# Queries and keys turned on VectorE from 32-wide blocks, a ring of single products, and other sizes for the second half

## The chip, the cores and the metric

The kernel runs on one core of a Trainium2 chip. Its time is the device time of one execution in microseconds; the median of three runs is given. One profiled execution gives the trace.

## The reference

Three stages follow each other. First attention over 8 batches, 8 heads, 576 rows and 64 dimensions, with keys and values averaged over 8 neighbouring rows, so 72 keys:

```python
k_p = k.reshape(B, H, Sp, pool, D).mean(axis=3)      # pool = 8, Sp = 72
v_p = v.reshape(B, H, Sp, pool, D).mean(axis=3)
scores = scale * np.matmul(q, k_p.transpose(0, 1, 3, 2))
scores = scores - np.max(scores, axis=-1, keepdims=True)
attn = np.exp(scores)
attn = attn / (np.sum(attn, axis=-1, keepdims=True) + 1e-09)
x = np.matmul(attn, v_p)                             # then 4608 tokens x 512
h = x @ w_in                                         # 512 -> 2048
y = np.maximum(0.01 * h, h) @ w_out1                 # 2048 -> 512
out = ((y @ w1) * (y @ w2)) @ w3 @ w_out2            # 512 -> 1024 -> 1024 -> 512
```

## The kernel before, in words

Every large float32 product is made of three products of halves of the numbers: high by high, high by low, low by high (`high_low`, L619). w3 and w_out2 are multiplied once (the folds), so the last stage needs one matrix.

**Start.** A plan written out by hand (`start_plan`) sets the order on all engines: folds of w3 and w_out2, and in between the attention of head pairs 0 to 4 (`EARLY` = 5). POOL splits the weights of the first network into high and low.

**Main loop.** 9 tiles of 512 tokens, 16 steps each. In step s TensorE makes the first layer of the next step (`first`, 12 products of 512 columns) and then the second layer of this one (`second`, 12 products). Between them ScalarE copies h (`step`), VectorE takes the maximum (`leaky`, L1172), ScalarE copies the high part, VectorE makes the low part (`low_of_g`, L1167), for which `second` waits. One head pair of attention is spread over four steps of the tiles 0 to 6, 27 pairs in all: in the first of them TensorE turns the queries and the pooled keys (`qk`: six transposes at L637, one at L639), ScalarE (`copy_qk`) and VectorE (`copy_q`, L1099) copy them out of PSUM, VectorE sums the values (`pool_values`, L1093), TensorE makes the scores (`scores`, L650) and VectorE shifts them (L1106, L1108). In the second VectorE normalizes, in the second and third it turns the probabilities in blocks of 32 (`turn_probs`, L1141), in the third it sums the keys of the next pair (`pool_keys`, L1085). In the fourth TensorE multiplies by the values (`pv`, L679), and ScalarE and VectorE copy x (`copy_x`, L1148).

```python
dve.tensor_reduce(k_sum[:, :].rearrange("p (h d) -> p h d", h=2), raw_k[:, :, :].rearrange("p h (j d) -> p h d j", d=D),
                  AX_X, ALU.add).then_inc(keys_pooled, 1)
```

SP issues the loads of the next pair in one order: keys (one transfer, 72 partitions with 2 runs of 2 KB), queries (two transfers of 96 partitions with 6 runs of 64 numbers), values, then the store of x.

In the tiles 0 to 3 POOL also prepares the sums of blocks of w1 and w2 for the second half (`prep`, 16 blocks), waiting for TensorE ahead of each (L347).

**Second half.** y @ w1 and y @ w2 are multiplied in a scheme with seven products of blocks (`MADE`) in place of eight. Tokens go in five pairs of blocks (`BLOCKS`), 512 columns for the first pair and 448 for the other four; a pair has two halves of four groups, a group seven products of blocks of six matmuls each (`block`, L776). The weights come through a ring of five slots, each with all seven sums for one half of the depth (896 KB), and SP loads two when a group is done. After four groups the rows of the output are made (`rows`, L797), in blocks of 128 tokens. The first two row blocks are begun before the fourth group's product is split. ScalarE copies the rows of the first half and VectorE adds those of the second, and both make high and low of the next pair's y meanwhile.

Of the kernel before, what the change touches and what calls it, by code (L numbers as in the profile page):

```python
# [31 lines left out]
F32 = mybir.dt.float32  # L32
# [5 lines left out]
P = 128  # L38
# [8 lines left out]
def build(nc, q, k, v, w_in, w_out1, w1, w2, w3, w_out2, out):  # L47
# [19 lines left out]
    RING = 5  # L67

    BLOCKS = [NT] + [448] * 4
# [11 lines left out]
    q_v = q.rearrange("b h (u p) d -> b h p u d", p=96)  # L81
    w_in_v = w_in.rearrange("(k p) f -> p k f", p=P)
# [8 lines left out]
    wc_dram = nc.dram_tensor("w1_w2_sums_scratch", (STEPS2, 2, P, 1792), F32).ap()  # L91
    wfs_dram = nc.dram_tensor("w3_w_out_split_scratch", (STEPS2, P, 2, DM), F32).ap()

    with ExitStack() as ctx:
# [22 lines left out]
        ring = fr[:, 18432:27392].rearrange("p (c r i m) -> p c r i m", c=RING, r=2, i=7)  # L117
# [10 lines left out]
        raw_q = att[0:ROWS, 0:768].rearrange("p (u d) -> p u d", u=U)  # L128
        raw_k = att[0:SP, 768:1792].rearrange("p (h n) -> p h n", h=2)
# [47 lines left out]
        values_in = sem("values_in")  # L177
        keys_pooled = sem("keys_pooled")
# [136 lines left out]
        BEFORE = {0: "qk"}  # L315
# [6 lines left out]
        def _(pool):  # L322
# [19 lines left out]
            def prep(n):  # L342
# [11 lines left out]
                if n:  # L354
                    pool.wait_ge(prep_stored, DMA * n)
# [5 lines left out]
                pool.dma_start(wc_dram[f, j], staged.bitcast(F32).rearrange("p r n -> p (r n)")  # L361
                               ).then_inc(prep_stored, DMA)

            def split_wf(f):
# [6 lines left out]
                pool.wait_ge(prep_stored, DMA * 2 * STEPS2)  # L371
# [75 lines left out]
        def _(sp):  # L447
# [23 lines left out]

            def load_next_values(n, b, i):
                sp.wait_ge(values_pooled, n + 1)
                load_heads(v_v, raw_v, b, i, values_in)

            def load_next_pair(n, b, i):

                load_next_keys(n, b, i)
                load_next_values(n, b, i)
# [36 lines left out]
            for what, n, *more in start_plan():  # L516
# [6 lines left out]
                if what == "qk":  # L523
# [56 lines left out]
            sp.wait_ge(prep_stored, DMA * 2 * STEPS2)  # L580
# [3 lines left out]
            for n in range(RING):  # L584
                sp.wait_ge(g_used, last + 10 + n)
                load_ring(n)
            store_tile(TILES - 1, y_rows(TILES - 1))
            sp.wait_ge(io_stored, BASE + 4 * DMA * TILES)
            for pair in range(len(BLOCKS)):
                for half in range(2):  # L590
                    for f in range(4):
                        group = STEPS2 * pair + 4 * half + f
                        sp.wait_ge(block_done, made(group, 6))
                        for n in (2 * group + RING, 2 * group + RING + 1):
                            if n < 2 * GROUPS:
                                load_ring(n)
# [16 lines left out]
        def _(pe):  # L613
# [28 lines left out]
            def scores(n):  # L642


                pe.wait_ge(qk_copied, n + 1)
                pe.wait_ge(q_copied, n + 1)
                for u in range(U):
                    for h in range(2):
                        dims = slice(h * D, (h + 1) * D)
                        last = pe.matmul(ps[0:ROWS, SECOND + h, u * SP:(u + 1) * SP],  # L650
                                         q_t[dims, u * ROWS:(u + 1) * ROWS], k_t[dims, :],
# [96 lines left out]
            def block(n, i):  # L748

                pair, size = n // STEPS2, BLOCKS[n // STEPS2]  # L750
                s_, m_, role = MADE[i]
                if i == 0:
                    for j in range(2):
                        pe.wait_ge(ring_in[(2 * n + j) % RING], DMA * ((2 * n + j) // RING + 1))
# [17 lines left out]
                for j in range(2):  # L772
                    sh, sl = (ring[:, (2 * n + j) % RING, r, s_, :] for r in range(2))
# [563 lines left out]
```

## Time and profile before

| What | us |
|---|---|
| median of 3 runs (1517.09 to 1518.74) | 1517.47 |
| profiled execution, its own time | 1519.7 |
| its span | 1518.0 |
| TensorE busy in the span | 1500.5 |
| VectorE busy | 906.4 |
| ScalarE busy | 447.6 |
| POOL busy | 270.0 |

The granted TensorE clock is 1.000 over the whole span. TensorE's busy time is from records whose ends are modelled, so the spacing of its products, in the chain of work, says more than their own durations. The main loop lasts to about 967 us, the second half from there to the end.

### The profile page before, as it was taken

The page shows a single profiled execution, that of the slowest core. Times are in us where ns is not written, and L with a number is a line of the kernel's source. Part 1 is how long each engine was busy: PE and PEld are TensorE (multiplying, and loading weights), DVE is VectorE, ACT ScalarE, POOL GpSimd, SP SyncE. Part 2 cuts the span into 40 slices and gives each one's busy share as a digit, 9 for nine tenths or more (in the row PEclk, how much of TensorE's full clock was granted, in tenths as well). Part 3 has the DMA queues.
Part 4 walks back from the last instruction along what each step waited for, and adds up shares of the span by engine and source line. Part 5 has one row for each costly group of instructions (what it writes and reads, how often), then busy time and mean ns, then how long its engine had stood idle before and what let it go on. Part 6 is the DMA issues. An engine that isn't in the chain of part 4 may idle for free.

```text
span 1518.0 us, 20865 instructions
## 1 busy us (share of the span) xinstructions
PE 1500.5 (99%) x7564; PEld 1239.3 (82%) x7564; DVE 906.4 (60%) x1356; ACT 447.6 (29%) x831; POOL 270.0 (18%) x290
## 2 busy tenths in 40 slices
PE   7999999999999999999999999999999999999999
PEld 5777778787777787877788888888889889888987
DVE  5777888887878888878752233433533524525423
ACT  4422322322323223223222222322222323223221
POOL 2688344052210110200000010001002010020000
PEclk9999999999999999999999999999999999999999
DMA  6664453344331423332111021464375466547532
GB/s 197 200 180 140 133 152 124 106 136 145 96 111 59 138 66 102 116 98 65 40 37 56 0 84 41 155 252 164 142 297 201 173 223 232 208 156 277 221 124 102
DMA packets 101533, 210.57 MB, mean 139 GB/s; under 512 B 45152, under 2 KB 49248, under 8 KB 101472
## 3 DMA queue, kind: packets, MB, share of 16 engines
q1 hardware_dynamic: 93024, 176.18, 34.2%
q0 software_dynamic: 8448, 33.56, 6.5%
q8 instruction: 39, 0.64, 0.2%
q14 instruction: 22, 0.18, 0.0%
HBM read 161.48 MB, written 48.23 MB: 138 GB/s over the span
## 4 chain that ended last, share of the span: by engine, by line
PE 89%; DVE 5%; issue 2%; DMA 2%; ACT 1%; SPq 0%; POOL 0%; DVEq 0%; ACTq 0%
PE ps L619 48%; PE ps L776 23%; PE ps L797 13%; PE ps L679 2%; PE ps L650 2%; DVE att L1141 1%; PE ps L637 1%; DVE ps L1172 1%; DMA att<-in_q 1%; ACT fr L879 1%; DVE att L1106 1%; DVE ps L1115 1%; DMA io<-in_moe_w 1%; DMA io<-in_moe_w_out 0%; DVE att L1108 0%
## 5 line engine op out<-in xcount | busy, mean ns | idle before, releaser
L619 PE MATMUL ps<-fr 128*128 128x512 f32 x3648 | 862.8, 394 | 2.7 <-DVE fr L1181 1.4
L619 PEld LDWEIGHTS ps<-fr 128*128 128x128 f32 x3648 | 676.5, 188 | 159.5 <-issue 14.0
L776 PE MATMUL ps<-fr 128*128 128x448 f32 (+1 forms) x1680 | 351.9, 370 | 0.0
L776 PEld LDWEIGHTS ps<-fr 128*128 128x128 f32 x1680 | 315.5, 188 | 33.8
L797 PE MATMUL ps<-fr 128*128 128x512 f32 x864 | 199.4, 389 | 0.0
L797 PEld LDWEIGHTS ps<-fr 128*128 128x128 f32 x864 | 162.2, 188 | 33.2
L1172 DVE TENSOR_TENSOR ps<-g,ps 128x512 f32<-128x512 f32 x144 | 99.8, 693 | 134.5 <-ACT g L879 133.0
L879 ACT ACTIVATE att<-ps 128x448 f32<-128x448 f32 (+4 forms) x237 | 103.4, 458 | 250.5 <-PE ps L776 131.9
L879 ACT ACTIVATE g<-ps 128x512 f32<-128x512 f32 x152 | 90.7, 597 | 276.4 <-PE ps L619 272.4
L879 ACT ACTIVATE fr<-ps 128x512 fp32r<-128x512 f32 (+1 forms) x168 | 97.3, 586 | 194.5 <-DVE ps L1172 180.8
L1167 DVE TENSOR_TENSOR fr<-ps,fr 128x512 fp32r<-128x512 f32 x144 | 99.5, 691 | 85.6 <-ACT fr L879 85.6
L1141 DVE STREAM_TRANSPOSE att<-att 32x384 f32<-32x384 f32 x243 | 137.8, 567 | 3.4
L388 POOL TENSOR_TENSOR att<-fr 128x896 f32<-128x896 f32 (+1 forms) x5 | 10.8, 2170 | 667.1 <-DMA fr<-y_scratch 667.1
L879 ACT ACTIVATE fr<-att 128x448 fp32r<-128x448 f32 (+3 forms) x100 | 65.6, 663 | 177.7 <-DVE att L1281 133.9
L1276 DVE TENSOR_TENSOR att<-att,ps 128x448 f32<-128x448 f32 (+1 forms) x40 | 25.4, 634 | 102.8 <-PE ps L776 102.8
L1264 DVE TENSOR_TENSOR fr<-att,fr 128x448 fp32r<-128x448 f32 (+1 forms) x80 | 51.1, 639 | 52.4 <-ACT fr L879 52.4
L1273 DVE TENSOR_TENSOR att<-att,ps 128x448 f32<-128x448 f32 (+1 forms) x40 | 25.2, 629 | 94.6 <-PE ps L776 94.6
L1085 DVE TENSOR_REDUCE att<-att 72x128 f32<-72x1024 f32 x32 | 62.0, 1939 | 5.2 <-DMA att<-in_k 2.7
L1093 DVE TENSOR_REDUCE att<-att 72x128 f32<-72x1024 f32 x32 | 63.2, 1976 | 0.0
L892 ACT ACTIVATE ps<-att 96x432 f32<-96x432 f32 x64 | 34.0, 532 | 85.4 <-DVE att L1108 85.4
L650 PEld LDWEIGHTS ps<-att 64*96 64x96 f32 x768 | 36.1, 165 | 12.5 <-issue 10.9
L1115 DVE TENSOR_REDUCE ps<-ps 96x12 f32<-96x864 f32 (+1 forms) x37 | 34.7, 937 | 16.1 <-ACT ps L892 16.1
(69 smaller groups left out, 843.5 us busy)
## 6 DMA issues: line engine op xcount, KB each, us to landing
fr<-w_w_sums_scratch SPq DMA_DIRECT2D x80, 896.0 KB, 4.8
fr<-w_w_out_split_scratch SPq DMA_DIRECT2D x40, 512.0 KB, 7.4
w_w_sums_scratch<-fr POOLq DMA_DIRECT2D x16, 896.0 KB, 4.1
att<-in_k SPq DMA_DIRECT2D x32, 288.0 KB
att<-in_q SPq DMA_DIRECT2D x64, 144.0 KB, 3.6
att<-in_v SPq DMA_DIRECT2D x32, 288.0 KB
y_scratch<-io SPq DMA_DIRECT2D x36, 256.0 KB, 2.3
io<-x_scratch SPq DMA_DIRECT2D x8, 1024.0 KB, 5.2
```

The lines of the kernel that those rows point to most:

```text
L619: last = pe.matmul(dst, s_, m_, start=start and j == 0 and e == 0, stop=stop and j == len(terms) - 1 and e == 2)
L650: last = pe.matmul(ps[0:ROWS, SECOND + h, u * SP:(u + 1) * SP], q_t[dims, u * ROWS:(u + 1) * ROWS], k_t[dims, :], start=True, stop=True)
L776: done = pe.matmul(dst, st, mv, start=i < 3 and j == 0 and e == 0, stop=j == 1 and e == 2, skip_group_check=True)
L797: done = pe.matmul(ps[:, n % 4, :], st, mv, start=f == 0 and e == 0, stop=f == 3 and e == 2, skip_group_check=True)
L879: return act.activation(dst, src, ACT.Copy, scale=scale)
L1085: dve.tensor_reduce(k_sum[:, :].rearrange("p (h d) -> p h d", h=2), raw_k[:, :, :].rearrange("p h (j d) -> p h d j", d=D), AX_X, ALU.add). ...
L1093: dve.tensor_reduce(v_sum[:, :, :], raw_v[:, :, :].rearrange("p h (j d) -> p h d j", d=D), AX_X, ALU.add).then_inc(values_pooled, 1)
L1115: dve.tensor_reduce(power_sums[:, heads.start * U:heads.stop * U].rearrange("p (h u) -> p h u", u=U), powers[:, heads], AX_X, ALU.add).the ...
L1141: last = dve.transpose(dst[keys, :, rows], src[rows, :, keys])
L1167: dve.tensor_tensor(g_l[:, b, :], ps[:, FIRST + b, :], g_h[:, b, :], ALU.subtract).then_inc(g_low, 1)
L1172: dve.tensor_tensor(ps[:, FIRST + b, :], g[:, b, :], ps[:, FIRST + b, :], ALU.max).then_inc(g_ready, 1)
L1264: dve.tensor_tensor(low, sums[:, (n % 2, 2 + n % 2)[t], 0:size], high, ALU.subtract).then_inc(prod_low, 1)
```

## The change

From pair 5 on the queries and keys no longer pass through TensorE. The loads bring them in blocks of 32 dimensions: partition p of a block of 32 partitions holds 18 runs of 32 numbers of the queries, and for the keys 24 of each 32 partitions hold 24 runs of 32. VectorE sums the keys in this layout (`pool_blocks`, 128x768 to 128x96), and turns queries (`turn_queries`, 128x576) and keys (`turn_keys`, 128x96) by its transpose of 32x32 blocks, straight into SBUF. The queries of a pair are turned in the last step of the pair before, ahead of its `copy_x`. The waits for `x_act` and `x_dve` move from `qk` to `scores`, and the scale from the copy of the keys to the exponential. The partitions that no key fills are zeroed once, in the start. The transposes and copies of pairs 0 to 4 stay.

In the second half the pairs have 512, 512, 512, 384 and 384 columns. A slot of the ring now holds one of the seven sums over both halves of the depth (256 KB), there are 17, and SP loads one after each product. POOL stores its sums by two transfers a block, in runs of 128 numbers. A third row block is begun ahead.

```diff
-    RING = 5
-    BLOCKS = [NT] + [448] * 4
+    RING = 17
+    BLOCKS = [NT] * 3 + [384] * 2
...
+    q_blocks = q.rearrange("b h (c i) (g j) -> b h g i c j", i=32, j=32)
+    k_blocks = k.rearrange("b h (i n) (g j) -> b h g i n j", i=24, j=32)
...
-    wc_dram = nc.dram_tensor("w1_w2_sums_scratch", (STEPS2, 2, P, 1792), F32).ap()
+    wc_dram = nc.dram_tensor("w1_w2_sums_scratch", (STEPS2, 7, P, 2, 2, P), F32).ap()
-        ring = fr[:, 18432:27392].rearrange("p (c r i m) -> p c r i m", c=RING, r=2, i=7)
+        ring = fr[:, 18432:27136].rearrange("p (c j r m) -> p c j r m", c=RING, j=2, r=2)
...
+        KB = SP // 24
+        q_spread = att[:, 0:S].rearrange("p (c j) -> p c j", j=32)
+        k_spread = att[:, S:S + 32 * KB].rearrange("p (c j) -> p c j", j=32)
+        k_turned = att[:, S + 32 * KB:S + 64 * KB]
+        k_rows = att[:, 768:768 + 32 * KB * POOL].rearrange("p (c n j) -> p c n j", c=KB, j=32)
...
-                pool.dma_start(wc_dram[f, j], staged.bitcast(F32).rearrange("p r n -> p (r n)")
-                               ).then_inc(prep_stored, DMA)
+                for r in range(2):
+                    pool.dma_start(wc_dram[f, :, :, j, r, :].rearrange("i p m -> p i m"),
+                                   staged[:, r, :].bitcast(F32).rearrange("p (i m) -> p i m", m=P)
+                                   ).then_inc(prep_stored, DMA)
...
+            def load_blocks(b, i):
+                for h in range(2):
+                    for d in range(D // 32):
+                        at = (D // 32 * h + d) * 32
+                        sp.dma_start(q_spread[at:at + 32],
+                                     q_blocks[bass.ds(b, 1), 2 * i + h, d].rearrange("b i c j -> i (b c) j")
+                                     ).then_inc(queries_in, DMA)
+            def load_key_blocks(b, i):
+                for h in range(2):
+                    for d in range(D // 32):
+                        at = (D // 32 * h + d) * 32
+                        sp.dma_start(k_rows[at:at + 24].rearrange("p c n j -> p (c n) j"),
+                                     k_blocks[bass.ds(b, 1), 2 * i + h, d].rearrange("b i n j -> i (b n) j")
+                                     ).then_inc(keys_in, DMA)
+            def load_next_blocks(n, b, i):
+                sp.wait_ge(keys_pooled, n + 1)
+                if isinstance(n, int) and n < EARLY:
+                    sp.wait_ge(spread_set, 1)
+                load_key_blocks(b, i)
+                if isinstance(n, int) and n < EARLY:
+                    sp.wait_ge(qk_turned, n + 1)
+                else:
+                    sp.wait_ge(q_copied, n + 1)
+                load_blocks(b, i)
...
-                load_next_keys(n, b, i)
+                load_next_blocks(n, b, i)
...
+                if what == "qk" and n + 1 == EARLY:
+                    load_next_blocks(n, (n + 1) // PAIRS, (n + 1) % PAIRS)
...
-            def load_ring(n):
-                f, j = n // 2 % STEPS2, n % 2
-                sp.dma_start(ring[:, n % RING].bitcast(F32).rearrange("p r i m -> p (r i m)"), wc_dram[f, j]
-                             ).then_inc(ring_in[n % RING], DMA)
+            def load_ring(k):
+                n, i = divmod(k, 7)
+                sp.dma_start(ring[:, k % RING].bitcast(F32), wc_dram[n % STEPS2, MADE[i][0]]
+                             ).then_inc(ring_in[k % RING], DMA)
...
-                        sp.wait_ge(block_done, made(group, 6))
-                        for n in (2 * group + RING, 2 * group + RING + 1):
-                            if n < 2 * GROUPS:
-                                load_ring(n)
+                        for i in range(7):
+                            if 7 * group + i + RING < 7 * GROUPS:
+                                sp.wait_ge(block_done, made(group, i))
+                                load_ring(7 * group + i + RING)
...
-                early = isinstance(n, int) and n < EARLY
-                if early and n == 0:
+                if n == 0:
                     pe.wait_ge(first_queries, 2 * DMA)
                 else:
                     pe.wait_ge(keys_in, 3 * DMA * n)
                 pe.wait_ge(keys_pooled, n + 1)
-                if early and n:
+                if n:
                     pe.wait_ge(probs_ready, 2 * n)
-                if not early:
-                    pe.wait_ge(x_act, n)
-                    pe.wait_ge(x_dve, n)
...
+                early = isinstance(n, int) and n < EARLY
                 pe.wait_ge(qk_copied, n + 1)
                 pe.wait_ge(q_copied, n + 1)
+                if not early:
+                    pe.wait_ge(x_act, n)
+                    pe.wait_ge(x_dve, n)
+                keys = k_t if early else k_turned[:, 0:SP]
...
-                s_, m_, role = MADE[i]
-                if i == 0:
-                    for j in range(2):
-                        pe.wait_ge(ring_in[(2 * n + j) % RING], DMA * ((2 * n + j) // RING + 1))
+                _, m_, role = MADE[i]
+                k = 7 * n + i
+                pe.wait_ge(ring_in[k % RING], DMA * (k // RING + 1))
...
                     rows(half, 1, range(3))
+                    rows(half, 2, range(3))
                     for i in range(c):
-                        rows(half, i, [3] if i < 2 else range(4))
+                        rows(half, i, [3] if i < 3 else range(4))
...
-            def exp(n):
+            def exp(n, scale=1.0):
                 for h in range(2):
                     act.wait_ge(shifted, 2 * n + h + 1)
-                    act.activation(powers[:, h], probs[:, h, :, 0:SP], ACT.Exp).then_inc(exp_done, 1)
+                    act.activation(powers[:, h], probs[:, h, :, 0:SP], ACT.Exp, scale=scale).then_inc(exp_done, 1)
...
+                if n == EARLY - 1:
+                    dve.wait_ge(keys_pooled, EARLY)
+                    dve.memset(k_rows[:, :, :, :], 0.0).then_inc(spread_set, 1)
+            def pool_blocks(n):
+                dve.wait_ge(keys_in, 4 * DMA * n - (4 * EARLY - 4 - 3 * (EARLY - 1)) * DMA)
+                if isinstance(n, int) and n == EARLY:
+                    dve.wait_ge(qk_turned, n)
+                dve.tensor_reduce(k_spread[:, :, :], k_rows[:, :, :, :].rearrange("p c n j -> p c j n"),
+                                  AX_X, ALU.add).then_inc(keys_pooled, 1)
...
-            def copy_q(n):
-                dve.wait_ge(qk_turned, n + 1)
-                dve.tensor_copy(q_t[:, HS:S], ps[:, SECOND + 1, 0:HS]).then_inc(q_copied, 1)
+            def turn_queries(n):
+                dve.wait_ge(queries_in, 4 * DMA * n - (4 * EARLY - 4) * DMA)
+                dve.wait_ge(scores_done, n)
+                dve.transpose(q_t[:, :], q_spread[:, :, :].rearrange("p c j -> p (c j)")).then_inc(q_copied, 1)
+            def turn_keys(n):
+                dve.wait_ge(keys_pooled, n + 1)
+                dve.wait_ge(scores_done, n)
+                dve.transpose(k_turned[:, :].rearrange("p (i c) -> p c i", c=KB), k_spread[:, :, :]).then_inc(qk_copied, 1)
...
+            turn_queries(EARLY)
...
-                        copy_q(n)
+                        turn_keys(n)
                         pool_values(n)
                     if attend and j == 1:
                         dve.wait_ge(exp_done, 2 * n + 2)
                         normalize(n, 3 * (n + EARLY), slice(0, 2))
                     if attend and j == 2 and f < STEPS - 2:
                         turn_probs(n, 1)
+                    if attend and j == 3 and (f // 4 < pairs - 1 or pairs == PAIRS):
+                        turn_queries(n + 1)
...
-                        pool_keys(n + 1)
+                        pool_blocks(n + 1)
...
+                    if pair + 1 < len(BLOCKS):
+                        for i in range(len(row_blocks(BLOCKS[pair])), 7):
+                            low_of_y(pair + 1, i)
```

## Rows read from the trace of the kernel before

**Rows 1.** The page, parts 1 and 4: busy time and chain, whole span.
```profile
PE 1500.5 (99%) x7564; PEld 1239.3 (82%) x7564; DVE 906.4 (60%) x1356; ACT 447.6 (29%) x831; POOL 270.0 (18%) x290
...
PE 89%; DVE 5%; issue 2%; DMA 2%; ACT 1%; SPq 0%; POOL 0%; DVEq 0%; ACTq 0%
```

**Rows 2.** The chain over one head pair: start, us, what.
```profile
199.77 16.55 PE ps L619 x72
216.32 1.12 PE ps L679 x8
217.44 2.99 PE ps L619 x12
220.43 0.50 PE ps L637 x6
...
220.99 2.79 PE ps L619 x12
223.78 1.17 PE ps L650 x24
```

**Rows 3.** The chain, tiles without attention and the second half.
```profile
774.09 193.39 PE ps L619 x852
...
972.92 34.00 PE ps L776 x150
...
1143.00 32.83 PE ps L776 x162
```

**Rows 4.** The timeline over the same pair: start, us, engine, line.
```profile
215.56 0.69 DVE L1167 TENSOR_TENSOR fr<-ps,fr 128x512 fp32r<-128x512 f32 x1 [0.67 <-ACT fr L879]
216.17 1.94 DVE L1085 TENSOR_REDUCE att<-att 72x128 f32<-72x1024 f32 x1
...
218.02 0.45 DVE L1148 TENSOR_SCALAR att<-ps 128x288 f32<-128x288 f32 x1
...
219.86 0.69 DVE L1167 TENSOR_TENSOR fr<-ps,fr 128x512 fp32r<-128x512 f32 x1 [0.66 <-ACT fr L879]
...
223.82 0.60 ACT L879 ACTIVATE g<-ps 128x512 f32<-128x512 f32 x1 [2.26 <-PE ps L619]
```

**Rows 5.** Busy time in the stretch 221 to 246 us, one pair.
```profile
221.00:246.00 25.00, 25.00 (x136) 19.82 (x135) 19.79 (x29) 6.68 (x13) 14.30 (x20) 1.00 0.45 140
```

**Rows 6.** Groups by line with shapes apart: count, busy us, mean ns, idle before.
```profile
L776 PEld LDWEIGHTS ps<-fr 128*128 128x128 f32 x1680 | 315.5, 188 | 33.8
...
L1141 DVE STREAM_TRANSPOSE att<-att 32x384 f32<-32x384 f32 x243 | 137.8, 567 | 3.4
...
L1264 DVE TENSOR_TENSOR fr<-att,fr 128x448 fp32r<-128x448 f32 x64 | 40.1, 626 | 41.3 <-ACT fr L879 41.3
...
L330 POOL DMA_DIRECT2D raw<-in_moe_w_in x16 | 12.7, 791 | 31.0 <-DVE att L1085 21.7 <-POOL fr L402 9.3
...
L1099 DVE COPY att<-ps 128x288 f32<-128x288 f32 x27 | 12.3, 455 | 9.2 <-PE ps L639 9.2
...
L1264 DVE TENSOR_TENSOR fr<-att,fr 128x512 fp32r<-128x512 f32 x16 | 11.1, 693 | 11.2 <-ACT fr L879 11.2
...
L332 POOL DMA_DIRECT2D raw<-in_moe_w_out x16 | 8.9, 559 | 0.0
...
L1076 DVE MEMSET att<- 96x288 f32 x1 | 0.3, 298 | 1.5 <-PEq L1325 1.5
```

**Rows 7.** The chain in the start, 40 to 99 us.
```profile
45.65 10.03 DMA att<-in_q
...
74.47 1.91 DVE att L1093
...
96.69 0.46 DVE att L1099
...
97.28 1.24 PE ps L650 x24
```

**Rows 8.** The query loads (page, part 6) and the longest waits of POOL.
```profile
att<-in_q SPq DMA_DIRECT2D x64, 144.0 KB, 3.6
...
POOL raw L347 <- PE ps L619: 167.9, 13, 43.2
```

More of the change, by code:

```diff
@@ L177, in build @@
         values_in = sem("values_in")
+        queries_in = sem("queries_in")
+        spread_set = sem("spread_set")
         keys_pooled = sem("keys_pooled")
@@ L313, in rows_of_kind @@
             return sum(h % 2 == half % 2 and (h, k) <= (half, i) for h, k in ROW_BLOCKS)
-        BEFORE = {0: "qk"}
         BETWEEN = {0: "scores", 3: "pv"}
@@ L354, in prep @@
                 if n:
-                    pool.wait_ge(prep_stored, DMA * n)
+                    pool.wait_ge(prep_stored, 2 * DMA * n)
                 pool.wait_ge(prep_sum, 4 * n + 4)
@@ L370, in split_wf @@
                 pool.wait_ge(wf_raw, DMA * (f + 1))
-                pool.wait_ge(prep_stored, DMA * 2 * STEPS2)
+                pool.wait_ge(prep_stored, 2 * DMA * 2 * STEPS2)
                 if f:
@@ L522, in _ @@
                     load_early("w3", n + 2)
-                if what == "qk":
+                if what == "qk" and n + 1 < EARLY:
                     load_next_keys(n, (n + 1) // PAIRS, (n + 1) % PAIRS)
+                if what == "qk" and n + 1 == EARLY:
+                    load_next_blocks(n, (n + 1) // PAIRS, (n + 1) % PAIRS)
                 if what == "early_turn" and more[0] == 0:
@@ L578, in store_rows @@
                                  ).then_inc(rows_stored, DMA)
-            sp.wait_ge(prep_stored, DMA * 2 * STEPS2)
+            sp.wait_ge(prep_stored, 2 * DMA * 2 * STEPS2)
             sp.wait_ge(wf_stored, DMA * STEPS2)
@@ L583, in _ @@
             load_y(0)
-            for n in range(RING):
-                sp.wait_ge(g_used, last + 10 + n)
-                load_ring(n)
+            for k in range(RING):
+                sp.wait_ge(g_used, last + (18432 + 512 * (k + 1) - 1) // 2048 + 1)
+                load_ring(k)
             store_tile(TILES - 1, y_rows(TILES - 1))
@@ L650, in scores @@
                         last = pe.matmul(ps[0:ROWS, SECOND + h, u * SP:(u + 1) * SP],
-                                         q_t[dims, u * ROWS:(u + 1) * ROWS], k_t[dims, :],
+                                         q_t[dims, u * ROWS:(u + 1) * ROWS], keys[dims, :],
                                          start=True, stop=True)
@@ L772, in block @@
                 for j in range(2):
-                    sh, sl = (ring[:, (2 * n + j) % RING, r, s_, :] for r in range(2))
+                    sh, sl = (ring[:, k % RING, j, r, :] for r in range(2))
                     mh, ml = (moving[:, m_, r, j, 0:size] for r in range(2))
@@ L847, in tile @@
                     attend = f // 4 < pairs
-                    stages = {"qk": lambda: qk(n), "scores": lambda: scores(n), "pv": lambda: pv(n)}
-                    if attend and f % 4 in BEFORE:
-                        stages[BEFORE[f % 4]]()
+                    stages = {"scores": lambda: scores(n), "pv": lambda: pv(n)}
                     if f + 1 < STEPS:
@@ L883, in copy_qk @@
                 act.wait_ge(qk_turned, n + 1)
-                if isinstance(n, int) and n < EARLY:
-                    copy(q_t[:, HS:S], ps[:, SECOND + 1, 0:HS])
+                copy(q_t[:, HS:S], ps[:, SECOND + 1, 0:HS])
                 copy(q_t[:, 0:HS], ps[:, SECOND, 0:HS])
                 copy(k_t[:, :], ps[:, SECOND, HS:HS + SP], SCORE_SCALE).then_inc(qk_copied, 1)
-            def exp(n):
+            def exp(n, scale=1.0):
                 for h in range(2):
                     act.wait_ge(shifted, 2 * n + h + 1)
-                    act.activation(powers[:, h], probs[:, h, :, 0:SP], ACT.Exp).then_inc(exp_done, 1)
+                    act.activation(powers[:, h], probs[:, h, :, 0:SP], ACT.Exp, scale=scale).then_inc(exp_done, 1)
             def early_copy(n, h):
@@ L980, in tile @@
                     j, attend = f % 4, f // 4 < pairs
-                    if attend and j == 0:
-                        copy_qk(n)
                     if attend and j == 1:
-                        exp(n)
+                        exp(n, SCORE_SCALE)
                     if attend and j == 3:
@@ L1211, in _ @@
                 if what == "pool_keys":
-                    pool_keys(n)
+                    if n < EARLY:
+                        pool_keys(n)
+                    else:
+                        pool_blocks(n)
                 if what == "pool_values":
```

1 line of the change is left out of this document (removed).

## The prediction, made before the changed kernel was run

> **What bounds the kernel now.** I read the page's first part and its chain first. TensorE is busy 99% of the span, and 89% of the chain that ended last lies on it [rows 1]. So an edit gains what it takes off TensorE's queue, and loses what it adds to any engine for which TensorE then stands still.
>
> Next I read the chain inside one head pair of the main loop. One pair takes 25.18 us: 72 products 16.55, the value product (L679) 1.12, 12 products 2.99, seven transposes (L637 and one of L639, up to 220.99) 0.56, 12 products 2.79, the scores (L650) 1.17 [rows 2]. Tiles without attention give the bare price of a 512 column product: 193.39 / 852 = 0.2270 us, and the second half 0.2267 (34.00 / 150) [rows 3]. So 72 products should take 16.32; the 0.23 more is what it costs to go from the small float32 products back to the long ones. The transposes sit between two runs of 12 that together take 5.78 where 24 bare ones take 5.44.
>
> In the second half the chain holds nothing but products: 32.83 us for the 162 of half a pair at 448 columns, 202.7 ns each [rows 3].
>
> VectorE comes second. Its timeline over one pair [rows 4] shows where it is near the edge. Two steps after the scores the low part of g (L1167) is done at 216.25, and the products that need it start at 217.44: 1.2 us of slack. After the value product the next one is done at 220.55 and needed behind the next scores, at 224.95: 4.4 us. Over the 25 us from 221 VectorE is busy for 19.79 [rows 5].
>
> **The turning of queries and keys, on TensorE.** For pairs 5 to 31, 27 of them, the seven transposes go. What stays from the end of the value product to the next scores is 24 products and one change of kind: 5.44 + 0.23 = 5.67 us, against 2.99 + 0.56 + 2.79 = 6.34. That is 0.67 us a pair. The scores' new waits for the copies of x are met long before: VectorE's copy ends at 218.5 [rows 4], the scores start at 223.8. I count 26 pairs here, 17.4 us, and the first one apart. ScalarE loses two copies; it is not on the path, so nothing is gained. The scale moves into the exponential's operand, at no price: the instruction is the same.
>
> **The same on VectorE.** Gone: the copy of 0.455 us (L1099 [rows 6]) and the key sum of 1.94 (L1085 [rows 4]). New: a transpose of 128x576, one of 128x96, a sum over 768 elements. The nearest transpose is 567 ns for 384 elements [rows 6]; two tensor operations of one kind, 626 ns at 448 and 693 at 512, give 1.05 ns an element. So 768 ns for 576 (bounds 567 and, in proportion, 851), and 265 for 96 (bounds 142, in proportion, and 567). The strided sum is 1454 ns in proportion to 1940 for 1024; by the tensor operations' slope 768 elements are 962, if the slow stride does not matter. I take 1454. Sum: 2.49 added against 2.39 removed, within -0.7 and +0.5 us a pair. What counts is place. The query transpose lies behind the key sum and ahead of the copy of x and the leaky step: 216.17 + 1.45 + 0.77 + 0.44 ends at 218.8 instead of 218.5, so the low part is done 0.35 us later, where 4.4 us were free (3.8 without the transposes). The values' sum then ends by 223.2, before ScalarE's copy that the next leaky step waits for (224.42 [rows 4], 0.67 earlier without the transposes). At the turn of a tile that step is up to 1 us later against TensorE, which the 1.2 us of slack still hold. So 0, but with the thinnest cover of all edits.
>
> **The start.** The main loop's first scores, at 97.28, wait for VectorE already, behind its copy at 96.69 [rows 7]. The new zeroing of 128x768 stands on the chain, ahead of the sum at 74.47 for which L679 waits [rows 7]; a memset of 288 elements took 298 ns [rows 6], so 0.80 us for 768 (bounds 0.30 and 0.80), and all after it shifts. Then the query transpose (0.77) and the key transpose (0.27) stand where the copy did: 96.69 + 0.80 + 0.77 + 0.27 + 0.13 = 98.66. The first scores are 1.4 us later than before. This pair gives nothing back.
>
> **Transfers.** Per pair 2304 query pieces and 2304 key pieces of 128 bytes replace 1152 of 256 and 144 of 2 KB, in eight issues of 576 pieces instead of three. A query load of 576 pieces took 3.6 us to land [rows 8]. The keys are issued after the copy of x at 218.7 and used a pair later, at 241.3; one after the other at 3.6 they need 14.4 of these 22.6 us. Behind them the queries have until 243. On SP the five more issues stand ahead of the values' load and the store of x; both have a step or more in hand, and SP only waits between pairs. The Trainium skill, DMA: Bandwidth & Descriptors, Specifications, asks for at least 512 bytes a piece for full rate; the trace's 256 byte loads land in time. By that rule the keys would only come nearer to their limit, which is the rival below.
>
> POOL stores the sums as two transfers of 896 pieces instead of one. Its issues cost 559 ns for 128 pieces (L332) and 791 for 512 (L330) [rows 6], 0.6 ns a piece, so 1.0 us each and 1.5 more per block, 16 times. POOL waits 168 us for TensorE ahead of these blocks (L347 [rows 8]): 0, and 24 us at most of idle POOL time if that cover were gone.
>
> **The ring.** The same bytes come in 280 transfers of 256 KB instead of 80 of 896 KB, each asked for 17 products ahead, at least 17 x 1.07 = 18 us. The products show no wait for the ring now and will show none. 0.
>
> **The sizes.** Products and columns are the same in number: 1680 of them, 336 at 512 and 1344 at 448 before, 1008 at 512 and 672 at 384 after. The trace has no 384. The line through 226.7 and 202.7 gives 178.7 ns; in proportion to 226.7 it is 170.0; no cheaper than 448 it is 202.7. Before 76.2 + 272.4 = 348.6 us; after 228.5 + 120.1 = 348.6 by the line. So 0, with -5.8 and +16.1 as bounds. I take the line, since both rows lie on it and nothing in them shows a floor. The row blocks stay 36. The Trainium skill, TensorE: Matmul & The Clock Gate, Back-to-back issue gap, gives N/2.4 + 2.5 ns, 162.5 for 384, with which the sum would be 10.9 us lower; its 215.8 for 512 is under the 226.7 of the rows, so I do not use it.
>
> With narrower products the additions of VectorE that TensorE waits for have 6 x 0.1787 = 1.07 us instead of 1.22 to end in. At 448 columns such an operation is 0.63 us [rows 6], at 384 it is 0.56: it fits, with 0.4 us. The third row block brought forward would cover a wait that TensorE does not have now, as the chain shows none there: 0.
>
> **Sum.** -17.4 + 1.4 = -16.0 us. The profiled execution took 1519.7 by its own time, with a span of 1518.0; it should come to 1503.7. The median of the runs is 2.2 lower, so 1517.47 - 16.0 = 1501.5.
>
> **Rivals.**
> (a) The narrow products meet a floor. A weight load is 188 ns long in the records (L776 [rows 6]); if a product can't be shorter, 384 columns cost 188: +6.3, 1507.8; at 448's own 202.7 it is +16.1 and 1517.6, no change. For: 448 and 512 are all that the trace shows. Against: 96 column weights change every 82 ns in the transposes (0.50 / 6 [rows 2]), so loads overlap well. The Trainium skill, TensorE: Matmul & The Clock Gate, LDWEIGHTS, has P/1.2, 107 ns for 128 columns, by which there is no floor and the time stays 1501.5.
> (b) VectorE falls behind. With both transposes at twice my price and the key sum at its old 1.94 it is 1.5 us later still. In an ordinary pair that is about 1.0 behind ScalarE's copy, inside the 1.2 of slack; at the turn of a tile it is 2.5, and 1.3 us of stall in each of 6 tiles: +8, 1509.5. For: VectorE is 79% busy there [rows 5]. Against: at its usual price every piece lies where 3.8 us are free.
> (c) The other side: the keys' small pieces come late. VectorE waits for them in front of the leaky step, so after 22.6 + 3.4 us of cover TensorE stands still. It decides from 26.6 / 4 = 6.7 us a load on: there the 0.6 us gained per pair are used up. At 7.0 us it costs 2.0 a pair, +52, 1553. For: one query load took 10.03 us to land in the start [rows 7]. Against: the median is 3.6.
>
> **Chances.** Forecast 0.79; (a) 0.07; (b) 0.07; (c) 0.05; the rest is small. A measurement of this kernel can tell about 0.2%, 3 us. The forecast and most of (a) and (b) are faster: 0.88; within 0.2% 0.05; slower 0.07. The range goes down to 1495.7, the forecast with 384 at 170.0 ns, and up to 1509, which takes in 384 at 188 ns and a small stall; beyond it lie (b), (c) and the far end of (a).
>
> **What would show it.** From the end of L679 to the next scores 5.7 us in the chain; 512 products unchanged at 226.7; 384 ones at 178.7 in the stretch of a half; first scores at 98.7; no wait of the new key sum for its DMA; VectorE's query transpose at 0.77. A key sum that waits for a DMA, a TensorE gap before each value product, or 384 columns at over 185 ns would make it wrong.

## The result and the profile after

The changed kernel takes 1502.35 us (median of 4 runs, 1500.72 to 1503.47) beside 1518.03 for the kernel before: a ratio of 0.9894, interval 0.9883 to 0.9906, so 15.7 us faster. 1501.5 was forecast, 16.0 us under the 1517.47 that the median of before then was. The profiled execution took 1501.86 us by its own time, with a span of 1500.2 us, 17.8 under the one of before. That is more than 15.7 mainly because the profiled execution of before was a long one (1519.7).

Parts of the chain of the kernel after: the main loop around one pair, the start of the second half, and two halves, one at 512 and one at 384 columns (start us, us, what). L664 are the long products, L725 the value product, L696 the scores, L821 the products of the second half, L842 its rows:

```profile
149.71 16.55 PE ps L664 x72
166.26 1.12 PE ps L725 x8
...
215.86 1.12 PE ps L725 x8
216.99 5.71 PE ps L664 x24
222.69 1.17 PE ps L696 x24
...
958.38 34.00 PE ps L821 x150
...
1254.86 36.72 PE ps L821 x162
...
1314.70 28.10 PE ps L821 x162
```

The transposes between two runs of 12 products [rows 2] are gone: from the value product to the scores it is 5.71 us instead of 6.34. The products of a half are 36.72 / 162 = 226.7 ns at 512 columns and 28.10 / 162 = 173.5 at 384.

The groups of the new operations (count, busy us, mean ns, idle before), with POOL's stores last:

```profile
L1136 DVE TENSOR_REDUCE att<-att 128x96 f32<-128x768 f32 x27 | 40.0, 1482 | 0.2
...
L1150 DVE STREAM_TRANSPOSE att<-att 128x576 f32<-128x576 f32 x27 | 20.6, 763 | 0.0
...
L1155 DVE STREAM_TRANSPOSE att<-att 128x96 f32<-128x96 f32 x27 | 8.0, 297 | 0.0
...
L1130 DVE MEMSET att<- 128x768 f32 x1 | 0.7, 698 | 0.2 <-DVE att L1126 0.2
...
L374 POOL DMA_DIRECT2D w_w_sums_scratch<-fr x32 | 32.0, 1002 | 5.1 <-POOL fr L371 4.9 <-issue 0.2
```

Over 27 pairs VectorE is idle for only 0.2 us in all ahead of the key sum, so the keys are always there. The timeline of SP shows when they are loaded (start us, us for all four, line):

```profile
144.79 4.42 SPq L498 DMA_DIRECT2D att<-in_k  x4
149.31 4.41 SPq L490 DMA_DIRECT2D att<-in_q  x4
```

The last key load is issued by 149.21, and the key sum that uses them starts at 165.94.

The start went another way than I drew it. The timeline of TensorE, and after it the busy time in a stretch behind the first scores (columns: stretch, its length, busy of PE, PEld, DVE, ACT and POOL with counts, granted clock, DMA share, GB/s):

```profile
91.73 3.33 PE L664 MATMUL ps<-fr 128*128 128x512 f32 x14
97.81 1.32 PE L696 MATMUL ps<-att 64*96 64x72 f32 x24 [2.74 <-DVE att L1155]
```

```profile
99.00:101.90 2.90, 2.90 (x9) 2.27 (x8) 2.13 (x4) 0.60 (x1) 2.72 (x3) 0.50 0.94 223
```

TensorE stands still for 2.74 us ahead of the first scores, and then works at a granted clock of 0.50, the lower of its two levels (1.2 GHz), for some 3 us. The chain has the 72 products behind the first scores at 18.04 us where the later pairs shown have 16.55:

```profile
99.12 18.04 PE ps L664 x72
```

**Where the 17.8 us of span come from.** From the first scores to the second half: 972.92 - 97.28 = 875.6 before [rows 3, 7], 958.38 - 97.81 = 860.6 after, so -15.1. That is 26 x 0.63 = -16.4 for the transposes and +1.5 for the stretch at half clock. The first scores are 0.5 later (97.81 against 97.28), and the second half is 1518.0 - 972.92 = 545.1 before and 1500.2 - 958.38 = 541.8 after: -3.3, almost all from 672 products at 173.5 ns.

**The 0.5 us of the start.** It is a mixture of what the change costs and of two things that vary from execution to execution. The chains of before and of after (start us, us, what):

```profile
71.28 2.00 DVE att L1085
...
89.26 4.76 DMA w_w_out_scratch<-g
...
94.09 0.61 ACT g L879
```

```profile
70.11 2.00 DVE att L1126
...
88.92 5.01 DMA w_w_out_scratch<-g
...
94.00 0.61 ACT g L923
```

The sum of the keys of pair 4 happens to start 1.17 us earlier. From it to ScalarE's copy at 94 it is 22.81 us before and 23.89 after, of which a store of the last fold takes 4.76 and 5.01 to land; without the store that is 0.83 more, where the zeroing is. From that copy to the first scores it is 3.19 and 3.81, so 0.62 more, where the two transposes are. The change itself thus costs the start 1.45 us. The same store took 3.64 us in one and 5.16 in another of the profiles below, so the time of the first scores moves by more than this cost.

### The profile page after: what moved, and what is told of

Same layout as the page of the kernel before. It is cut to its first block, busy times and chain, and to the rows that moved or that the text cites. A ratio compares the mean times of both kernels' runs of the same rounds, so it can differ in the third digit from the quotient of the medians.

```text
span 1500.2 us, 21197 instructions
## 1 busy us (share of the span) xinstructions
PE 1482.2 (99%) x7375; PEld 1216.7 (81%) x7375; DVE 903.2 (60%) x1384; ACT 434.0 (29%) x777; POOL 294.1 (20%) x306
## 4 chain that ended last, share of the span: by engine, by line
PE 90%; DVE 5%; issue 2%; DMA 1%; ACT 1%; POOL 0%; SPq 0%; DVEq 0%; ACTq 0%
PE ps L664 49%; PE ps L821 23%; PE ps L842 13%; PE ps L725 2%; PE ps L696 2%; DVE att L1197 1%; DVE ps L1228 1%; ACT fr L923 1%; DVE att L1162 1%; DVE ps L1171 1%; DMA io<-in_moe_w 1%; DVE att L1164 0%; DMA io<-in_moe_w_out 0%; DMA w_w_out_scratch<-g 0%; DVE fr L1257 0%
## 5 line engine op out<-in xcount | busy, mean ns | idle before, releaser
L664 PE MATMUL ps<-fr 128*128 128x512 f32 x3648 | 857.8, 394 | 1.7 <-DVE fr L1237 1.3
L664 PEld LDWEIGHTS ps<-fr 128*128 128x128 f32 x3648 | 680.5, 189 | 160.6 <-issue 14.4
L821 PE MATMUL ps<-fr 128*128 128x512 f32 (+1 forms) x1680 | 348.6, 367 | 0.0
L821 PEld LDWEIGHTS ps<-fr 128*128 128x128 f32 x1680 | 306.1, 188 | 40.0
L842 PE MATMUL ps<-fr 128*128 128x512 f32 x864 | 199.4, 389 | 0.0
L842 PEld LDWEIGHTS ps<-fr 128*128 128x128 f32 x864 | 162.1, 188 | 33.3
L923 ACT ACTIVATE att<-ps 128x512 f32<-128x512 f32 (+4 forms) x183 | 88.9, 497 | 225.6 <-PE ps L821 131.7
L402 POOL TENSOR_TENSOR att<-fr 128x1024 f32<-128x1024 f32 (+1 forms) x5 | 10.9, 2178 | 680.6 <-DMA fr<-y_scratch 680.6
L923 ACT ACTIVATE fr<-att 128x512 fp32r<-128x512 f32 (+3 forms) x100 | 65.6, 664 | 176.9 <-DVE att L1343 133.1
L1338 DVE TENSOR_TENSOR att<-att,ps 128x512 f32<-128x512 f32 (+1 forms) x40 | 25.4, 634 | 99.6 <-PE ps L821 99.6
L1335 DVE TENSOR_TENSOR att<-att,ps 128x512 f32<-128x512 f32 (+1 forms) x40 | 25.1, 628 | 96.0 <-PE ps L821 96.0
L1326 DVE TENSOR_TENSOR fr<-att,fr 128x512 fp32r<-128x512 f32 (+1 forms) x80 | 51.1, 639 | 52.5 <-ACT fr L923 52.5
L1144 DVE TENSOR_REDUCE att<-att 72x128 f32<-72x1024 f32 x32 | 62.1, 1940 | 0.0
L696 PEld LDWEIGHTS ps<-att 64*96 64x96 f32 x768 | 36.1, 165 | 14.1 <-issue 14.1
L696 PE MATMUL ps<-att 64*96 64x72 f32 x768 | 40.8, 253 | 2.7 <-DVE att L1155 2.7
```

What stands on the lines that cost most here:

```text
L664: last = pe.matmul(dst, s_, m_, start=start and j == 0 and e == 0, stop=stop and j == len(terms) - 1 and e == 2)
L821: done = pe.matmul(dst, st, mv, start=i < 3 and j == 0 and e == 0, stop=j == 1 and e == 2, skip_group_check=True)
L842: done = pe.matmul(ps[:, n % 4, :], st, mv, start=f == 0 and e == 0, stop=f == 3 and e == 2, skip_group_check=True)
L923: return act.activation(dst, src, ACT.Copy, scale=scale)
L1144: dve.tensor_reduce(v_sum[:, :, :], raw_v[:, :, :].rearrange("p h (j d) -> p h d j", d=D), AX_X, ALU.add).then_inc(values_pooled, 1)
L1326: dve.tensor_tensor(low, sums[:, (n % 2, 2 + n % 2)[t], 0:size], high, ALU.subtract).then_inc(prod_low, 1)
```

## The experiments

Times are medians, with the ratio to the kernel before on the same chip and its 95% interval; where a single run is named, there is one time and one profile. "Products" in counts such as 162 are single matmuls; a product of blocks is six of them.

**1. The sizes alone**, on the kernel before.

```diff
-    BLOCKS = [NT] + [448] * 4
+    BLOCKS = [NT] * 3 + [384] * 2
...
+                    rows(half, 2, range(3))
...
```

> The kernel before with the five pairs at 512, 512, 512, 384, 384 and the third row block begun ahead; attention and ring as before. Theory (a product costs 32 cycles beside its columns at 512 and 384, so 173.5 ns, and 448 alone is dearer): the chain shows 28.1 us for 162 products of 384 columns and the time falls by 3.5 us. Rival, the line through 512 and 448 (178.7 ns): 28.9 us and no change. Second rival: the ring of single products is what makes 384 cheap; then 384 is dearer here than 173.5.

Measured: ratio 1.0021 (1.0003 to 1.0039), 3 us slower, not 3.5 faster. The chain of a 384 half in this kernel:

```profile
1328.49 20.83 PE ps L776 x120
1349.32 1.32 issue
1350.63 7.52 PE ps L776 x42
1358.15 2.08 PE ps L797 x9
```

The products themselves are cheap (20.83 / 120 = 173.6 ns), so the line through 448 and 512 falls, and so does the thought that the new ring makes them cheap. But there is a gap in each half. SP's timeline and the landing of the ring's loads (KB each, median us) in this kernel name it:

```profile
1336.86 0.81 SPq L565 DMA_DIRECT2D fr<-w_w_sums_scratch  x2
1337.71 1.21 SPq L570 DMA_DIRECT2D fr<-w_w_out_split_scratch  x2
1344.14 0.80 SPq L565 DMA_DIRECT2D fr<-w_w_sums_scratch  x2
```

```profile
fr<-w_w_sums_scratch SPq DMA_DIRECT2D x27, 896.0 KB, 6.5
```

Of the two loads issued at 1344.14, when a group ended, the first already belongs to the group that is due at 1349.32, 5.2 us later, and such a load takes 6.5 to land; the products go on at 1350.63, 6.5 us after the issue. Between the issue and the use lie 30 matmuls, which at 448 columns take 6.1 us. The kernel before has no such gap, though its loads took 6.2 us there by the median: it stood just clear of one. In the changed kernel a load is asked for 17 products of blocks ahead, 17.7 us at 384 columns. The four 384 halves take 188.6 us here, from 1328.49 to the end of the rows, and 182.3 in the changed kernel: 6.3 us lost against 3.5 won.

**2. The ring alone**, on the kernel before.

```diff
-    RING = 5
+    RING = 17
...
-                        for n in (2 * group + RING, 2 * group + RING + 1):
+                        for i in range(7):
...
+                for r in range(2):
+                    pool.dma_start(wc_dram[f, :, :, j, r, :].rearrange("i p m -> p i m"),
...
```

> The kernel before with the ring of 17 single products and the two stores per block of POOL; nothing else. Theory: no wait for the ring before or after, so 0 within 1 us; the 448 products stay at 202.7 ns. Rival: finer loads or more packets change the spacing of the products; then the 162 products of a half at 448 are not 32.8 us.

Measured: 0.9997 (0.9987 to 1.0006): nothing. The 448 half stays at 32.83 us for 162 products. So the ring gives nothing by itself, and it is what lets the narrow products give something. Experiments 1 and 2 together with the second half after (-3.3) show it: +3, 0, and -3.3 for both.

**3. The turning alone**: the changed kernel with ring and sizes undone.

```diff
-    RING = 17
+    RING = 5
-    BLOCKS = [NT] * 3 + [384] * 2
+    BLOCKS = [NT] + [448] * 4
...
```

> The changed kernel with the ring of five slots and the sizes of before, so only the turning of queries and keys is new. Theory: 26 pairs give 0.63 us each (16.4), the start takes back 0.5 to 1.7 for the later scores and 1.5 for eight products at half clock behind them: 13 to 14.5 us faster. Rival: the time before that the sizes or the ring gave part of the 15.7, then under 11.

Measured: 0.9910 (0.9893 to 0.9926), 13.8 us faster. Its chain has the same 5.71 behind the value product. Its first scores came 1.21 us after the last product, without a stretch at half clock.

**4. Other widths**, a single run each.

```diff
-    BLOCKS = [NT] * 3 + [384] * 2
+    BLOCKS = [NT] * 3 + [448] + [320]
```

> The changed kernel with pairs of 512, 512, 512, 448 and 320 columns. Theory of 32 cycles with 448 as an exception: 320 costs (320 + 32) / 2.4 = 146.7 ns, 23.8 us for 162, and 448 stays at 202.7 with the new ring too. Rival, a fixed part that grows as the width falls (32 at 512, 38 at 448): 384 broke it already, but then 320 would be over 150 ns. Rival, a floor by the weight load: 320 at about 173.

Measured 1501.5 us. Chain of a 448 and a 320 half:

```profile
1313.74 32.83 PE ps L821 x162
...
1419.98 23.82 PE ps L821 x162
```

320 columns cost 147.0 ns and 448 still 202.7. Put as cycles of 2.4 GHz, the clock of these stretches (granted clock 1.00), the part of a product beside its columns is 32 at 512, 38 at 448, 32 at 384 and 33 at 320. Of these four 448 is the odd one, and not the start of a floor.

```diff
-    BLOCKS = [NT] * 3 + [384] * 2
+    BLOCKS = [NT] * 4 + [256]
```

> The changed kernel with four pairs of 512 columns and one of 256. Theory of 32 cycles a product: 120.0 ns at 256, 19.4 us for the 162 of a half, if ScalarE and VectorE keep up; a product of six matmuls then lasts 0.72 us, and the addition on VectorE (about 0.43) with its start still fits, so the time is that of the changed kernel. Rival: at 256 the copies, the additions or the ring are late and TensorE has gaps: 3 to 10 us slower.

Measured 1500.8 us. The chain of its last two halves:

```profile
1431.03 11.89 PE ps L821 x96
1443.50 8.63 DMA fr<-w_w_out_split_scratch
...
1464.09 20.07 PE ps L821 x162
```

20.07 / 162 = 123.9 ns, a little over the 120.0 expected, and in one of the halves TensorE stands for 1.08 us until a transfer has landed. The time is that of the changed kernel, by this single run. The measured prices say the same: 1344 x 226.7 + 336 x 123.9 ns make 346.3 us of products, where the changed kernel has 1008 x 226.7 + 672 x 173.5, 345.1.

**5. VectorE's cover.** The transpose of the queries made twice in the main loop, and in a second kernel five times (4 for 1 in the first line).

```diff
+                more = 1 if not (isinstance(n, int) and n == EARLY) else 0
+                for r in range(more):
+                    dve.transpose(q_t[:, :], q_spread[:, :, :].rearrange("p c j -> p (c j)")).then_inc(extra, 1)
+                    dve.wait_ge(extra, more * n - more * (EARLY + 1) + r + 1)
```

> The changed kernel with the transpose of the queries made twice in the main loop (0.8 us more of VectorE in the fourth step of each pair; the output is the same). Theory: 1.2 us idle ahead of the next leaky step and 3.8 of slack cover it: the period between scores stays 24.55 us, at the turn of a tile at most 0.5 more. Rival: VectorE is at its edge, and each pair shows the 0.8.

> The changed kernel with the transpose of the queries made five times (3.3 us more of VectorE in each pair). Theory: of the 3.3 the idle 1.2 and the slack of 1.2 two steps later are cover, so about 0.9 us a pair in the middle of a tile and more at its turn: 20 to 45 us slower than the changed kernel. Rival: the cover is larger (3.8 us), then the period stays near 24.6.

Twice: 1501.5 us in a single run, and inside a tile the period between scores is 24.55 us as before (120.08 to 144.63). The run looks free, but it is not. At the turn of each of six tiles TensorE waits for VectorE ahead of the scores, as here:

```profile
194.97 1.24 PE L697 MATMUL ps<-att 64*96 64x72 f32 x24 [0.40 <-DVE att L1160]
```

From the first scores to the second half it takes 862.5 us (95.47 to 958.01), where the changed kernel takes 859.0 in its second profile (97.09 to 956.05), so 3.5 us are lost in the loop, 2.1 of them in these six waits. The time hides them, as this execution's first scores came at 95.47, earlier than in any other profile with this start, and without a stretch at half clock.

Five times: 1563.6 us, 62 slower than with two, over my 20 to 45. TensorE's timeline of that run shows where it stands:

```profile
122.08 1.24 PE L697 MATMUL ps<-att 64*96 64x72 f32 x24 [1.65 <-DVE att L1160]
123.25 16.64 PE L665 MATMUL ps<-fr 128*128 128x512 f32 x72
139.81 1.19 PE L726 MATMUL ps<-att 72*64 72x288 f32 x8
140.93 5.78 PE L665 MATMUL ps<-fr 128*128 128x512 f32 x24
148.52 1.24 PE L697 MATMUL ps<-att 64*96 64x72 f32 x24 [1.81 <-DVE att L1160]
```

It waits ahead of the scores, for the transpose of the keys (L1160 there), and not ahead of the value product or behind the scores as I had it. The changed kernel shows how much room that transpose has, inside a tile and at the turn of one (timeline of VectorE, then chain):

```profile
145.86 0.30 DVE L1155 STREAM_TRANSPOSE att<-att 128x96 f32<-128x96 f32 x1
197.26 0.30 DVE L1155 STREAM_TRANSPOSE att<-att 128x96 f32<-128x96 f32 x1
```

```profile
148.54 1.17 PE ps L696 x24
...
198.15 1.17 PE ps L696 x24
```

It ends at 146.15 and at 197.56, so the real cover is 2.4 us inside a tile and 0.6 at its turn. The first holds the 0.8 us of one transpose more, and the second does not. In the run with five the four added transposes take 3.2 us, of which 0.8 should be left over, but TensorE waits 44.0 us in 27 pairs, 1.6 each. VectorE is late already when it comes to them: its key sum starts 0.66 us behind the start of the value product (140.47, 139.81), and 0.25 ahead of it in the changed kernel (141.39, 141.64). Besides this wait the granted clock is 0.98, 0.97 and 0.96 in the stretches 100 to 200, 200 to 400 and 400 to 770 us, where the changed kernel has 1.00 from 102 us on. An estimate from these three: it costs up to 2 + 6 + 15 = 23 us of TensorE's time, and with the wait that makes up the 62.

**6. The loads of the keys.** Four more transfers of 576 pieces ahead of them, which the key sum waits for too; a single run.

```diff
+                for g in range(4):
+                    sp.dma_start(spare[32 * g:32 * g + 32].rearrange("p (c j) -> p c j", j=32),
+                                 q_blocks[bass.ds(b, 1), 2 * i + g // 2, g % 2].rearrange("b i c j -> i (b c) j")
+                                 ).then_inc(keys_in, DMA)
...
-                dve.wait_ge(keys_in, 4 * DMA * n - (4 * EARLY - 4 - 3 * (EARLY - 1)) * DMA)
+                dve.wait_ge(keys_in, 8 * DMA * n - (8 * EARLY - 8 - 3 * (EARLY - 1)) * DMA)
```

> The changed kernel with four more transfers of 576 pieces of 128 bytes ahead of each pair's key loads, into spare memory, which the key sum also waits for. In the trace the key loads are issued from 144.8 to 149.2 us and used at 165.9. Theory: 4.4 us more on SP still leaves them over 8 us early, so the period stays 24.55 and the time within 1 us. Rival: the small pieces are near their limit; then the key sum waits for a transfer and the period grows.

Measured 1499.9 us. The period stays 24.54 us (121.98 to 146.52), and the key sum still waits 0.2 us in all. The extra four took SP only 2.07 us in this pair. Counted from the store of x ahead of them, the last key load was issued 7.7 us later (142.12, 149.81), where it was 5.1 before (144.13, 149.21). So the loads were held back by 2.6 us and not by 4.4, and the small pieces have at least that much cover; where it ends was not reached.

**7. The start.** The keys are turned right behind the queries, and for the first pair both ahead of the first leaky step.

```diff
-            leaky(0, 0)
-
             dve.wait_ge(early_turned, 2 * EARLY)
             turn_queries(EARLY)
+            turn_keys(EARLY)
+            leaky(0, 0)
...
                     if attend and j == 0:
-                        turn_keys(n)
                         pool_values(n)
...
                         turn_queries(n + 1)
+                        turn_keys(n + 1)
```

> The changed kernel, but the keys of a pair are turned right behind its queries, and for the first pair of the main loop both stand ahead of the first leaky step, where VectorE is idle. Theory: the first scores no longer wait for VectorE, TensorE's gap of 2.7 us ahead of them goes, and with it the stretch at half clock; 2.7 + 1.5 less what the first leaky step then costs (0.5 to 1): 3 to 4 us faster than the changed kernel. Rival: the half clock comes from the product of scores itself or from the transfers of that moment, and the 8 products stay at 427 ns; then 2 us at most.

Measured: 1498.95 us, 0.9871 (0.9855 to 0.9888). TensorE's timeline of that run:

```profile
89.70 5.42 PE L664 MATMUL ps<-fr 128*128 128x512 f32 x23
95.05 1.24 PE L696 MATMUL ps<-att 64*96 64x72 f32 x24
96.22 5.06 PE L664 MATMUL ps<-fr 128*128 128x512 f32 x21
```

The gap is gone and no product behind the scores is at half clock. The edit also moves the keys' transpose of every later pair. To set the version beside the changed kernel, both were timed on one chip:

> The changed kernel unaltered, beside the next run on the same chip, so that the two can be compared: 1502.4 us again within 1.5, a ratio to before of 0.989 to 0.990. By the theory on the start, its time varies by whether the gap ahead of the first scores is followed by a stretch at half clock (1.5 us).

> The version with both first transposes ahead of the first leaky step, timed beside the changed kernel on one chip. Theory: it is 2 to 4 us faster than the changed kernel there too, and no stretch at half clock follows the first scores. Rival: the 3.4 us between the medians of two chips was chance, and the two are within 1 us.

Measured: changed kernel 1501.46 us (1498.58 to 1503.41), 0.9890 (0.9876 to 0.9904); this version 1498.63 us (1497.40 to 1500.05), 0.9875 (0.9859 to 0.9891). It is 2.8 us faster here and 3.4 by the medians of the first runs, which were on two chips. The two intervals overlap, but the gap that it removes is gone in both profiles. In this pair of profiles neither kernel has a stretch at half clock, and the spans are 1497.8 and 1495.7 us: 2.1 us come from the gap alone. The first scores are 2.5 us earlier (94.59 against 97.09), and from them to the second half it is 859.3 us against 859.0, so moving the later transposes gave nothing. By its median it is the fastest version of this study.

With the zeroing moved off the chain as well (its old place behind the sum of the keys is left empty):

```diff
...
                 if what == "pool_values":
                     pool_values(n)
+                    if n == EARLY - 2:
+                        dve.wait_ge(keys_pooled, EARLY)
+                        dve.memset(k_rows[:, :, :, :], 0.0).then_inc(spread_set, 1)
```

> As the run before it, and the zeroing of the key rows stands behind the sum of the values of pair 3, off the chain. Theory: the 0.85 us by which the start was later comes back, 0.7 to 0.9 us faster than without. Rival: the sum of the values was not on the path, or the keys' loads, issued later, now hold up their sum: no gain.

Measured: 1500.16 us, 0.9879 (0.9863 to 0.9895). No gain; if anything the other way, within the noise. In its profile the store of the last fold took 5.47 us to land where it took 3.73 without, and the engines wait for it there. Whether the move causes that is open; in other versions with the zeroing in its old place the same store took 3.64 to 5.16.

**What the half clock follows.** TensorE's idle time ahead of the first scores, by the records, was 1.22 us in the kernel before, 1.13 with the sizes alone, 1.21 with the turning alone, 1.20 in a second profile of the changed kernel, 1.36 with the turn made twice, 1.56 with 256 columns and 2.87 with the added loads, all without a stretch at half clock behind. It was 1.53 with the ring alone, 1.73 with 320 columns and 2.74 in the first profile of the changed kernel, each with such a stretch, which cost 1.5 to 1.6 us. So the length of this gap alone does not decide, and what else does was not found. It is also no property of the change: the ring alone has the attention of the kernel before. Both profiles of the version without the gap have no stretch either, but as seven of the ten with a gap have none, that does not show that the gap sets it off.

## Why the prediction was right, and where its steps missed

The time, its sign and the place of the gain were right: it comes from the transposes that leave TensorE (13.8 us by experiment 3), VectorE's added work is covered in the main loop, and the loads come in time. Point by point:

- **A pair gives 0.67 us.** It gives 0.63. I took the cost of the change back to long products from behind the scores (0.23); behind the value product it is 5.71 - 5.44 = 0.27. [rows 2] had it already: the 12 products behind L679 take 2.99, and 12 bare ones 2.72. Over 26 pairs that is 1.0 us.
- **VectorE's prices.** 768, 265 and 1454 ns were forecast, 763, 297 and 1482 measured. The small transpose is off by 12%, the others by 2% or less.
- **The cover is 3.8 us.** This failed. What is late first is the transpose of the keys ahead of the scores, and its cover is 2.4 us inside a tile and 0.6 at its turn (experiment 5). I had followed the leaky step, whose result TensorE needs behind the scores, and not the transpose queued after it, for which the scores themselves wait.
- **The start costs 1.4 us.** It costs 1.45, apart from the store that lies between: zeroing 0.70 where 0.80 was forecast, two transposes of 0.77 and 0.27 where the copy of 0.46 was, the first scores behind VectorE. Missed was that this store's landing and the executions' earlier part move the first scores by more than that (97.81 instead of 98.7), and that the gap can be followed by 1.5 us of half clock.
- **A 384 product costs 178.7 ns.** It costs 173.5, so the term of the sizes is -3.5 and not 0. The line went through 448, which is dearer than its neighbours (experiment 4). The proportion to 512, 170.0, was nearer.
- **The ring is worth nothing.** True alone, and wrong as a part: without it the sizes lose 3 us (experiments 1 and 2). The step that failed is that the ring and the sizes were priced apart: I had compared the new ring's reach with the new products and never the old ring's. The third row block begun ahead, taken at 0, came with the sizes in every run and was not tried by itself.
- **POOL's stores.** 1.0 us each was forecast, 1.002 measured, covered.
- **The rivals.** (a), a floor: there is none at 384 or 320, though the products there take 173.5 and 147.0 ns and the record of a weight load 188. So the length of that record is no bound. The Trainium skill, TensorE: Matmul & The Clock Gate, LDWEIGHTS, puts a load of 128 columns at 107 ns; by that rule no floor is met at these widths, and the trace agrees down to 123.9 ns at 256 columns. (b), VectorE late: 0.8 us more is free inside a tile and costs at its turn, 3.2 is late in every pair. (c), keys late: in the pair shown the last of them is issued 16.7 us ahead of its use.

That the misses nearly balance is luck. For the profiled execution 1503.7 was forecast and 1501.86 measured: +1.0 for the pairs and +1.5 for the clock stand against -3.3 for the second half and -0.9 for the first scores, which came 0.5 us later and not 1.4, by an earlier key sum. The medians, 1501.5 and 1502.35, differ by 0.85 the other way, and four runs of one kernel spread over 2.75 us.

## What to carry to other kernels

When two edits come together, price each also on the kernel without the other: here a buffer change worth nothing alone turned a size change from 3 us lost to 3 us won. To find the cover of work added to an engine, list every operation queued behind it, take the one that someone waits for with the least room, and look at the turn of an outer loop apart from its inside. Judge a small edit by the stretch where it acts, as the time of a single run can hide it: here 3.5 us lost in the loop did not show in the total. A price read off a line through two sizes needs a third size, as one of the two may be the exception.

## What the runs showed of the hardware

Products of 128 rows with a fresh 128x128 weight load each took 226.7, 202.7, 173.5, 147.0 and 123.9 ns at 512, 448, 384, 320 and 256 columns; 512, 448 and 384 had the same price within 0.1 ns in the chains of several versions, 320 and 256 were in one run each. The steps are 24.0, 29.2, 26.5 and 23.1, so 448 and 256 stand above a straight line and nothing in the runs says why. Four loads of 576 pieces of 128 bytes had no fixed price on SP's queue: in the changed kernel it was held for 4.4 us by the keys' four and 4.4 by the queries' in the pair shown, and for 4.3 and 2.1 in the one at 219 us.
